# Expert stage of a fused kernel: a tile's x in two halves over two PSUM banks, and token numbers copied ahead of the next fetch

**Trace summary.** One profiled execution on the slowest core, in us unless ns is written; L12 is line 12 of the kernel. 1 busy time (PEld: TensorE's weight loads), 2 busy tenths in 40 slices (PEclk: granted clock), 3 DMA queues, 4 the chain that ended last, 5 costly groups with the idle time before them and its releaser, 6 DMA issues.

```text
span 1015.7 us, 19696 instructions
## 1 busy us (share of the span) xinstructions
PE 990.4 (98%) x6190; PEld 810.6 (80%) x6191; DVE 645.7 (64%) x1214; ACT 581.1 (57%) x1253; POOL 400.6 (39%) x388
## 2 busy tenths in 40 slices
PE   8988999999999999999999999999899999999997
PEld 5766778888888888888888888887788888888886
DVE  5877788777877886787778778853522523425222
ACT  7877787776676677666766766831523324325221
POOL 3676354444553554455445545622111111112111
PEclk9999999999999999999999999999999999999999
DMA  8999703950791096039001111105721511511100
GB/s 311 347 406 353 279 32 102 362 170 12 235 359 60 13 340 228 0 117 353 27 10 41 54 50 63 63 17 170 245 87 36 207 41 50 188 41 43 40 31 26
DMA packets 58033, 142.48 MB, mean 140 GB/s; under 512 B 4663, under 2 KB 10423, under 8 KB 57984
## 3 DMA queue, kind: packets, MB, share of 16 engines
q1 hardware_dynamic: 51424, 121.07, 34.3%
q0 software_dynamic: 6560, 20.77, 6.1%
HBM read 70.29 MB, written 72.32 MB: 140 GB/s over the span
## 4 chain that ended last, share of the span: by engine, by line
PE 88%; ACT 4%; DVE 3%; issue 2%; DMA 1%; POOL 1%; ACTq 0%; POOLq 0%; DVEq 0%
PE PS L675 26%; PE PS L517 26%; PE PS L548 14%; PE PS L557 13%; ACT prob L864 2%; PE PS L541 2%; PE PS L695 2%; PE PS L619 1%; DVE PS L1046 1%; PE PS L534 1%; PE PS L507 1%; PE PS L589 1%; PE PS L715 1%; ACT weights L885 1%; ACT out_t L855 0%
## 5 line engine op out<-in xcount | busy, mean ns | idle before, releaser
L517 PE MATMUL PS<-xs,weights 128*128 (+1 forms) x1152 | 282.7, 394 | 0.0
L517 PEld LDWEIGHTS PS<-xs,weights 128*128 128x128 f32 x1152 | 212.6, 188 | 43.1
L675 PE MATMUL PS<-weights,g_hi 128*128 128x512 f32 x768 | 238.0, 391 | 1.2 <-POOL g_lo L1407 0.7
L1407 POOL TENSOR_TENSOR g_lo<-g_sb,g_hi 128x512 fp32r<-128x512 f32 x96 | 124.2, 1294 | 275.3 <-ACT g_hi L944 275.3
L675 PEld LDWEIGHTS PS<-weights,g_hi 128*128 128x128 f32 x768 | 143.0, 188 | 35.0 <-issue 2.9
L675 PE MATMUL PS<-weights,g_lo 128*128 128x512 f32 x384 | 149.7, 390 | 0.0
L925 ACT ACTIVATE b_ln<-PS,cf 128x512 f32<-128x512 f32 x96 | 66.0, 687 | 141.8 <-PE PS L517 141.8
L548 PE MATMUL PS<-weights,xg_hi 128*128 (+1 forms) x432 | 136.0, 396 | 4.7 <-DVE xg_lo L1096 3.8
L557 PE MATMUL PS<-weights,h_hi 128*128 (+1 forms) x432 | 135.9, 396 | 1.1 <-DVE h_lo L1103 1.1
L1410 POOL TENSOR_TENSOR den<-den,b_r 128x512 f32<-128x512 f32 x96 | 128.8, 1342 | 2.1 <-ACT b_r L952 2.1
L1149 DVE SCALAR_TENSOR_TENSOR den<-den,b_r 128x512 f32<-128x512 f32 x96 | 65.8, 686 | 48.8 <-POOL den L1410 48.8
(11 more groups left out here) (194 smaller groups left out, 1576.1 us busy)
## 6 DMA issues: line engine op xcount, KB each, us to landing
rows_by_expert<-pad_rows SPq DMA_DIRECT2D x16, 1799.0 KB, 20.2
e_raw<-w_exp SPq DMA_DIRECT2D x34, 512.0 KB, 5.6
qk<-qk_all SPq DMA_DIRECT2D x32, 480.0 KB, 6.8
rows_by_expert<-pad_rows SPq DMA_DIRECT2D x8, 1542.0 KB, 21.0
vw<-v_all SPq DMA_DIRECT2D x32, 384.0 KB, 6.4
rows_by_expert<-pad_rows SPq DMA_DIRECT2D x8, 1285.0 KB, 18.4
w_raw<-w_mlp SPq DMA_DIRECT2D x16, 512.0 KB, 8.1
pad_rows<-rows_by_expert POOLq DMA_DIRECT2D x27, 257.0 KB, 3.0
```

The costliest lines, as they stand in the source:

```text
L517: last = pe.matmul(PS[:, H_BANK + f % 2, :], w[:, wp], rhs, start=k == 0, stop=k == 3 * KT - 1)
L675: last = pe.matmul(PS[:, ACC_BANK + s, :], gp[:, f % 2, s * P:(s + 1) * P], w[:, wp], start=f == 0 and k == 0, stop=f == FT - 1 and k == 2)
L1407: pool.tensor_tensor(g_lo[:, q], g_sb[:], g_hi[:, q].bitcast(F32), ALU.subtract).then_inc(g_lo_done, 1)
```

**Old kernel.**

| | us |
|---|---|
| median of 3 runs | 1019.02 |
| lowest and highest | 1019.0, 1022.04 |
| the profiled execution's own time | 1017.35 |
| its span | 1015.7 |
| PE busy | 990.4 (98%) |
| DVE busy | 645.7 (64%) |
| ACT busy | 581.1 (57%) |
| POOL busy | 400.6 (39%) |

**Task.**

```python
x = local_attention(q, k, v, mem_k, mem_v)      # chunks of 32, then [3072, 512]
x = rational_mlp(x, w_in, w_out, a, b)           # 512 -> 2048 -> 512
logits = x @ w_gate                              # top-1 of 8 experts
expert_idx, probs = argmax(logits), softmax(logits)
for e in range(8):
    mask = expert_idx == e
    h = maximum(x[mask] @ w1[e], 0)              # [n, 512] @ [512, 1024]
    out[mask] = probs[mask, e] * (h @ w2[e])     # [n, 1024] @ [1024, 512]
```

**Change tried.**

- x of a tile from tile 2 on is transposed into two banks (4 and 7), half of it each; ACT copies and DVE subtracts each half by itself, and the first product waits for the first half before its matmul 1 and for the second before its matmul 7. Tiles 0 and 1 keep one bank and one operation. The semaphores count two per tile.
- In POOL's loop, the copy of tile t's token numbers to `idx_s` stands ahead of the fetch of tile t + 3 and of the drain behind it.
- Ahead of the loop, the drain between the fetch of tile 4 and the scatter of tile 1 is left out.

```diff
-        def x_bank(t):
-            return 7 if isinstance(t, int) and t < 2 else 4
+        def x_halves(t):
+            return (7, 7) if isinstance(t, int) and t < 2 else (4, 7)
...
                 for kt in range(KT):
-                    last = pe.transpose(PS[:, x_bank(t), ...], xg[...], ident)
-                last.then_inc(tx_done, 1)
+                    last = pe.transpose(PS[:, x_halves(t)[kt // 2], ...], xg[...], ident)
+                    if kt % 2 and not early_tile(t):
+                        last.then_inc(tx_done, 1)
+                if early_tile(t):
+                    last.then_inc(tx_done, 2)
...
             def first_product(t):
-                pe.wait_ge(xg_lo_done, t + 1)
+                pe.wait_ge(xg_lo_done, t * 2 + 1)
                 pe.wait_ge(relu_done, t)
                 pe.wait_ge(e_lo_done, upto(e_lo_done, order * WCH - WCH // 2))
-                for half in range(2):
-                    last = half_product(off, half)
-                last.then_inc(w1e_done, 1)
+                half_product(off, 0, range(0, 6))
+                pe.wait_ge(xg_lo_done, t * 2 + 2)
+                half_product(off, 0, range(6, 12))
+                half_product(off, 1).then_inc(w1e_done, 1)
...
-            pe.wait_ge(xg_lo_done, 3)
-            half_product(0, 0)
+            pe.wait_ge(xg_lo_done, 5)
+            half_product(0, 0, range(0, 6))
+            pe.wait_ge(xg_lo_done, 6)
+            half_product(0, 0, range(6, 12))
...
             def upper_x(t):
-                act.wait_ge(tx_done, t + 1)
-                act.activation(xg_hi[...], PS[:, x_bank(t), :], ACT.Copy).then_inc(xg_hi_done, 1)
+                if early_tile(t): ...
+                for c in range(2):
+                    act.wait_ge(tx_done, t * 2 + (c + 1))
+                    act.activation(xg_hi[:, 2 * c:2 * c + 2]..., PS[:, x_halves(t)[c], 2 * c * P:2 * (c + 1) * P], ACT.Copy).then_inc(xg_hi_done, 1)
...
             def lower_x(t):
-                dve.wait_ge(xg_hi_done, t + 1)
-                dve.tensor_tensor(xg_lo[...], PS[:, x_bank(t), :], xg_hi[...], ALU.subtract).then_inc(xg_lo_done, 1)
+                if early_tile(t): ...
+                for c in range(2):
+                    dve.wait_ge(xg_hi_done, t * 2 + (c + 1))
+                    dve.tensor_tensor(xg_lo[:, 2 * c:2 * c + 2]..., PS[:, x_halves(t)[c], ...], xg_hi[:, 2 * c:2 * c + 2]..., ALU.subtract).then_inc(xg_lo_done, 1)
...
             fetch(4, col)
-            pool.drain()
             send_y(1)
             land_y(1)
...
             with pool.Fori(2, fetched) as t:
+                copy_idx(t)
                 fetch(t + 3, col_of(t + 3))
                 pool.drain()
-                finish_y(t)
+                send_y(t)
+                land_y(t)
```

More of the change, by code:

```diff
@@ L398, in h_banks, with early_tile @@
             return (6, 7) if isinstance(t, int) and t == 0 else (2, 3)
-        def x_bank(t):
-            return 7 if isinstance(t, int) and t < 2 else 4
+        def x_halves(t):
+            return (7, 7) if isinstance(t, int) and t < 2 else (4, 7)
+        def early_tile(t):
+            return isinstance(t, int) and t < 2
         def y_bank(t):
@@ L531, in transpose_x @@
                 if due(t):
-                    pe.wait_ge(xg_lo_done, t)
+                    pe.wait_ge(xg_lo_done, t * 2)
                 for kt in range(KT):
-                    last = pe.transpose(PS[:, x_bank(t), kt * P:(kt + 1) * P], xg[:, kt * P:(kt + 1) * P], ident)
-                last.then_inc(tx_done, 1)
+                    last = pe.transpose(PS[:, x_halves(t)[kt // 2], kt * P:(kt + 1) * P], xg[:, kt * P:(kt + 1) * P], ident)
+                    if kt % 2 and not early_tile(t):
+                        last.then_inc(tx_done, 1)
+                if early_tile(t):
+                    last.then_inc(tx_done, 2)
             def transpose_h(t):
@@ L649, in _ @@
                     if st.m == 0:
-                        pe.wait_ge(xg_lo_done, 1)
+                        pe.wait_ge(xg_lo_done, 2)
                         pe.wait_ge(e0_dve, 6)
@@ L719, in _ @@
             pe.wait_ge(rank_read, upto(rank_read, NSUB - SUBS))
-            pe.wait_ge(xg_lo_done, 2)
+            pe.wait_ge(xg_lo_done, 4)
             transpose_h(0)
@@ L808, in _ @@
             first_product(last_tile)
-            pe.sem_inc(tx_done, 1)
+            pe.sem_inc(tx_done, 2)
             order, off = load_sched(pe, R_ORD, t, 1, E), load_sched(pe, R_OFF, t, 0, WCH)
@@ L887, in upper_x @@
             def upper_x(t):
-                act.wait_ge(tx_done, t + 1)
-                act.activation(xg_hi[:].rearrange("p k t -> p (k t)"), PS[:, x_bank(t), :], ACT.Copy).then_inc(xg_hi_done, 1)
+                if early_tile(t):
+                    act.wait_ge(tx_done, t * 2 + 2)
+                    act.activation(xg_hi[:].rearrange("p k t -> p (k t)"), PS[:, x_halves(t)[0], :], ACT.Copy).then_inc(xg_hi_done, 2)
+                    return
+                for c in range(2):
+                    act.wait_ge(tx_done, t * 2 + (c + 1))
+                    act.activation(xg_hi[:, 2 * c:2 * c + 2].rearrange("p k t -> p (k t)"),
+                                   PS[:, x_halves(t)[c], 2 * c * P:2 * (c + 1) * P], ACT.Copy).then_inc(xg_hi_done, 1)
             def upper_h(t):
@@ L1094, in lower_x @@
             def lower_x(t):
-                dve.wait_ge(xg_hi_done, t + 1)
-                dve.tensor_tensor(xg_lo[:].rearrange("p k t -> p (k t)"), PS[:, x_bank(t), :],
-                                  xg_hi[:].rearrange("p k t -> p (k t)").bitcast(F32), ALU.subtract).then_inc(xg_lo_done, 1)
+                if early_tile(t):
+                    dve.wait_ge(xg_hi_done, t * 2 + 2)
+                    dve.tensor_tensor(xg_lo[:].rearrange("p k t -> p (k t)"), PS[:, x_halves(t)[0], :],
+                                      xg_hi[:].rearrange("p k t -> p (k t)").bitcast(F32), ALU.subtract).then_inc(xg_lo_done, 2)
+                    return
+                for c in range(2):
+                    dve.wait_ge(xg_hi_done, t * 2 + (c + 1))
+                    dve.tensor_tensor(xg_lo[:, 2 * c:2 * c + 2].rearrange("p k t -> p (k t)"),
+                                      PS[:, x_halves(t)[c], 2 * c * P:2 * (c + 1) * P],
+                                      xg_hi[:, 2 * c:2 * c + 2].rearrange("p k t -> p (k t)").bitcast(F32),
+                                      ALU.subtract).then_inc(xg_lo_done, 1)
             def lower_h(t):
@@ L1376, in load_tile @@
                     pool.wait_ge(meta_copied, t)
-                    pool.wait_ge(tx_done, t)
+                    pool.wait_ge(tx_done, t * 2)
                 pool.dma_start(xg[:, 0:XW], tiles_dram[bass.ds(col, 1)].rearrange("o p n -> (o p) n")).then_inc(gathered, 16)
```

**Forecast.** The expert stage was taken as PE-bound, with two waits for `xg_lo` to recover: 3.1 + 0.6 = 3.7 us, so 1015.3 us, taken as 1015.4 for the mid-product wait; 8 times in 10 within 1014.2 to 1017.8 us.

**After the run.** New time over old: 0.9937, so faster.

| | before | after |
|---|---|---|
| median of 5 runs, us | 1019.51 | 1014.01 |
| lowest and highest, us | 1019.0, 1022.04 | 1012.38, 1014.89 |
| profiled execution, us | 1017.35 | 1014.01 |
| its span, us | 1015.7 | 1012.3 |
| PE busy, us | 990.4 | 990.1 |

The changed kernel takes 0.9937 of the time before (95% interval 0.992 to 0.9954), which is 5.5 us less by the medians. Timed again in a later comparison it had 1014.26 against 1019.83 us, a ratio of 0.9947 (0.9933 to 0.996). PE does the same work; what went is its idle time.

What follows compares the result with a forecast made beforehand.

Steps and rivals of the forecast that it cites:

- the chain of causes: First expert switch in the loop: late `idx_s` delays `y_sb`, then the weight splits, then `xg_lo`; PE waits 3.1 us.
- the sum: Expert stage: 3.1 us at the first switch plus 0.6 us at tile 2, 3.7 us, giving 1015.3 us.
- The step that failed: Steady loop: PE has no idle time for x, so halves bring nothing there; their added fixed cost is hidden.
- 3.1 us for the first switch: First expert switch in the loop: `xg_lo` ready about 730.2 us, before PE asks at 730.7, so the 3.1 us wait goes.
- 0.6 us for tile 2: Tile 2's 0.7 us wait for x: the first half is ready about 0.5 us or more earlier; counted as 0.6 us.
- the new wait in mid-product: Middle of the first product: the second wait may cost a few hundredths per tile; 1015.4 us taken instead of 1015.3.
- The fear on the other side: First product: the mid-product wait exposes 188 ns of weight load in 25 tiles, 4.7 us, giving 1020.0 us; no separate chance.

Runs made afterwards that it cites:

- a version with a late fetch: Kernel before with only the copy to `idx_s` moved ahead of the fetch in POOL's loop, the drain ahead of it kept: 1018.69 us, ratio 0.9987.
- a version with both edits of POOL: Changed kernel with PE in the loop waiting for both halves of `xg_lo` ahead of the first product: 1015.47 us, ratio 0.9964.

**Why the prediction had the chain of causes right and the sum too small.**

**The measured cause.** The change takes 5.5 us off the time, mainly because PE no longer idles at the first expert switch inside the loop (where ACT and DVE split the eight weight chunks of a new expert ahead of a tile's x), nor runs slowly behind that idle time: from tile 3's first product to tile 6's it took 40.4 to 42.1 us in four profiles before and 37.5 and 39.0 us in two after. POOL's two edits do this. Alone they brought the kernel before from 1019.8 to 1015.3 us (ratio 0.9963, 0.9949 to 0.9977). The rest is x in halves, which saves 0.7 us at tile 2 and about 0.27 us at each of three later switches. With the halves alone the kernel took 1018.65 us (ratio 0.9988, 0.9975 to 1.0), and on top of POOL's edits they bring it to 1014.0 to 1014.3 us.

**The chain of causes was right.** The prediction said that PE waited 3.1 us because `xg_lo` (the low part of a tile's x) stood behind eight weight splits of DVE, these behind `y_sb` (the scaled result of an earlier tile), and `y_sb` behind the copy of token numbers, which POOL reached late. It put the copy at about 714 us, the first split at 720.3 and the end of `xg_lo` at 730.2. The changed kernel's trace has 712.18, 720.33 and 730.17. The wait went whole.

**The step that failed: the halves were put at nothing in the loop.** The prediction added 3.1 us for the first switch and 0.6 us for tile 2, gave 0.1 us back for the new wait in mid-product, and counted nothing for the halves in the loop, because PE had no idle time for x there. That holds for steady tiles and not for the three later expert switches. There `xg_lo` also stands behind the splits and is 0.10 to 0.16 us late, and a product that starts after even so short an idle takes 5.74 us instead of 5.46. Each switch lost 0.34 to 0.44 us before, and loses 0.09 to 0.17 after: 0.8 us over the three. It is the halves that do it, for with POOL's two edits alone each switch still lost 0.34 to 0.40 us, and with the halves alone 0.10 to 0.13. With two of the eight chunks split after x, these iterations fell to those of a steady tile (12.29 us), which shows that nothing else stretched them. The idle pieces of 0.15 us and the products of 5.74 us stood in the trace of the kernel before.

**The 3.1 us for the first switch came from one short execution.** The prediction took its waits from one profile, of an execution of 1017.35 us, and subtracted them from a median of 1019.02 us. For that execution 3.1 us was right: its stretch from tile 3's first product to tile 6's took 40.61 us, against 37.53 us in the changed kernel. Four profiles of the kernel before have 40.38, 40.61, 41.86 and 42.12 us, on average 41.24, so the average gain is 3.7 us against 37.53. It is 3.0 us against the average of both profiles of the changed kernel (37.53 and 38.98), one of which still waited 0.9 us. The two longer profiles have different reasons. In one, the copy of token numbers came 1.5 us later, because the drain ahead of tile 1's scatter and that scatter's landing took 0.8 and 0.7 us longer than in the first profile, and `h_lo` (the low part of h), also behind `y_sb`, then held PE 1.4 us more. In the other the copy wasn't late within the stage, but the granted clock fell to 0.50 (the 1.2 GHz level) after the idle time, and 24 matmuls took 7.34 us instead of 5.75.

The Trainium skill, in "TensorE: Matmul & The Clock Gate", under "HAM oscillation", describes this kind of loss: PE waits for data, its clock is taken down, and the next work starts slowly. The trace agrees: in a version with a late fetch, PE idled 1.0 and 1.29 us around four transposes, the clock was 0.50 in the 2 us from 740, and 24 matmuls took 7.29 us. A price per microsecond of idle time can't be read off, for in three of its four profiles the kernel before idled 3.1 us and kept its clock, and in the fourth it idled 2.9 us and lost it.

**Tile 2 was sized nearly right.** The prediction gave 0.6 us for x ready earlier. From tile 2's transposes to its first matmul it takes 2.07 us in all eight profiles with x whole and 1.37 or 1.38 us in eight with x in halves (SBUF addresses as before in all of them), so 0.7 us.

**The sum.** 3.0 to 3.7 us for the first switch, 0.7 for tile 2 and 0.8 for the later switches make 4.5 to 5.2 us, against 5.5 by the medians; the prediction had 3.7, or 3.6 with its allowance. The remaining 0.3 to 1.0 us is not placed. It lies within what one execution differs from the next: tile 0's first product starts between 659.96 and 662.00 us in the six profiles of the two kernels, and a steady tile takes 12.25 us in some executions and 12.29 in others. The time came out 0.2 us under the range of 1014.2 to 1017.8 us, and 1014.26 us when timed again, just inside it. The range was too narrow on the side of more gain: it allowed 1.2 us there, where executions of the kernel before differ by 6.7 us (1015.91 to 1022.65).

**The fear on the other side was unfounded.** A wait in the middle of a product was feared to break the overlap of weight load and matmul, 4.7 us in all. It cost nothing that can be seen: with that wait a steady tile takes 12.25 us in one profile and 12.29 in the others, the same two values as without it.

**The two edits of POOL don't add up, they meet two deadlines.** The token numbers must be copied by about 717 us, and tile 6's x must have landed by about 735 us. Leaving out the drain alone gave 1018.18 us and moving the copy alone 1018.69 us, ratios of 0.9986 and 0.9987 (intervals 0.9969 to 1.0002 and 0.9974 to 1.0001), neither clear of noise, where both together gave 0.9963. With the drain alone, the copy still sat behind the loop's own drain of 5.42 us and came at 721.55 us. With the copy alone it was in time (716.97 us), but the next fetch began 3.5 us later than in the changed kernel and took 6.1 us amid the next expert's weight loads, so PE waited for x instead. When those loads were held back until that x was in, the copy alone reached 1014.74 us (ratio 0.9954, 0.9939 to 0.9969), and that wait and the slow matmuls were gone from its trace. That shows the collision; the hold without the copy wasn't tried. The change doesn't rule the collision out: in a version with both edits of POOL, whose fetch began 2.5 us later than in the changed kernel's profile, PE idled 1.3 us behind it.

**The best version.** With two chunks of a new expert split after x, the last tile's h transposed during the product before it, and the weight loads held back, the kernel takes 1012.13 us, ratio 0.9928 (0.9913 to 0.9944) to the kernel before and about 2 us under the change by the medians.

**What to carry to other kernels.**

Where a wait hangs on DMAs that share the chip with larger ones, one profile gives one draw of it: look at two or three executions, and size the gain from the one that lies at the median, not from whichever was profiled. A short wait of TensorE cost more than its length here, 0.28 us in the product behind it and at times several matmuls at the lower clock, so even waits of 0.15 us are worth counting if they recur; they showed in the chain of the trace and not among the waits put down to `xg_lo`. Ask of a serial chain on a side engine which deadlines it has; shortening it for one may only move the wait to the next, and holding back a bulk load that isn't needed yet can be worth as much as the edit itself.

**What the runs showed of the hardware that was not expected.**

- An unused SBUF tile of 4 bytes per partition, declared ahead of the operand tiles, made the kernel 1.3% slower (ratio 1.0133, 1.0102 to 1.0163): 12 matmuls of 512 columns took 2.80 us instead of 2.72, through the whole kernel. 32 bytes did the same (1.0145, 1.0122 to 1.0169). The weights, declared ahead of it, didn't move. Which address matters, and by what rule, wasn't tried.
- A copy of 128x2 elements on GpSimd takes 0.18 us, but took 3.35 us in one execution while DVE split weights from two SBUF inputs. The Trainium skill, in "SBUF — State Buffer", under "SBUF: two separate sides", says that GpSimd and such a DVE instruction hold one pair of ports in turns, for a whole instruction; each split is 1.2 us long, so the copy would have stood behind nearly three of them. The trace agrees in direction; that it was the ports and nothing else wasn't tested.
- Without the drain in GpSimd's loop, the program ended 8.8 us after its last scatter was issued (1010.03 to 1018.8 us) instead of 2.4 us (1009.94 to 1012.3). The trace shows no instruction there, and the cause is open.
- The granted clock also falls for a moment at about 65 to 85 us in some executions and not in others: in five of 17 profiles, two of them of the kernel before, with 0.66 to 0.81 in the lowest window of 5 us.
- A steady tile of the expert stage takes 12.25 us in some executions of one kernel and 12.29 us in others, all through the stage (the kernel before: two profiles each). Why isn't known.
